# Moving the state updates within an attention unit, with the states' place on VectorE, the loads and the first tail moves changed

**Trace summary.** How to read it: one execution, slowest core, us unless ns; L and a number is a source line. 1 busy time by engine, 2 the same in 40 slices (tenths; PEclk the granted TensorE clock), 3 DMA queues, 4 the chain that set the end, 5 groups by cost and what they waited for, 6 DMA issues and landing times.

```text
span 711.0 us, 14575 instructions
## 1 busy us (share of the span) xinstructions
PE 699.2 (98%) x5731; PEld 596.4 (84%) x5731; DVE 337.8 (48%) x797; ACT 174.2 (24%) x306; POOL 201.0 (28%) x256
## 2 busy tenths in 40 slices
PE   8899999999999999999999999999999999999998
PEld 5699999999998888888888888888878888788886
DVE  6876676767422233141314142432465455645454
ACT  1231111111133111231111321213342324422232
POOL 8797565545434000350000420003500003400000
PEclk9999999999999999999999999999999999999999
DMA  8836643444154000140000320001400002001011
GB/s 227 233 116 191 204 113 101 129 134 121 38 183 130 0 0 0 44 133 0 0 0 0 88 88 0 0 0 37 140 1 1 0 0 66 22 1 44 1 43 44
DMA packets 26398, 47.53 MB, mean 67 GB/s; under 512 B 4160, under 2 KB 15728, under 8 KB 26224
## 3 DMA queue, kind: packets, MB, share of 16 engines
q1 hardware_dynamic: 26352, 46.89, 22.4%
HBM read 43.31 MB, written 2.38 MB: 64 GB/s over the span
## 4 chain that ended last, share of the span: by engine, by line
PE 95%; DVE 3%; ACT 1%; issue 1%; POOL 0%; DVEq 0%
PE psW L806 11%; PE psW L808 10%; PE psW L807 10%; PE psH L806 8%; PE psH L807 8%; PE psH L808 8%; PE psA L808 6%; PE psA L807 6%; PE psA L806 6%; PE psY L863 4%; PE psY L808 4%; PE psY L806 4%; PE psY L807 4%; PE psA L839 4%; PE psY L875 1%; PE psY L850 1%
## 5 line engine op out<-in xcount | busy, mean ns | idle before, releaser
L407 POOL TENSOR_TENSOR w_lo<-raw,w_hi 128x768 fp32r<-128x768 f32 x48 | 90.2, 1894 | 351.7 <-ACT w_hi L699 351.7
L806 PE MATMUL psW<-h_hi,w_hi 128*128 128x512 f32 (+1 forms) x384 | 138.2, 360 | 1.9 <-DVE h_lo L668 1.9
L808 PE MATMUL psW<-h_hi,w_lo 128*128 128x512 f32 (+1 forms) x384 | 134.1, 349 | 0.0
L807 PE MATMUL psW<-h_lo,w_hi 128*128 128x512 f32 (+1 forms) x384 | 134.0, 349 | 0.0
L806 PE MATMUL psH<-x,w_hi 128*128 (+1 forms) x324 | 111.3, 344 | 0.0
L807 PE MATMUL psH<-x,w_hi 128*128 (+1 forms) x324 | 110.8, 342 | 0.0
L808 PE MATMUL psH<-x,w_lo 128*128 (+1 forms) x324 | 110.7, 342 | 0.0
L806 PEld LDWEIGHTS psW<-h_hi,w_hi 128*128 128x128 f32 x384 | 72.3, 188 | 15.0 <-issue 2.7
L808 PEld LDWEIGHTS psW<-h_hi,w_lo 128*128 128x128 f32 x384 | 72.4, 188 | 9.4
L807 PEld LDWEIGHTS psW<-h_lo,w_hi 128*128 128x128 f32 x384 | 72.4, 188 | 9.2
L628 DVE SCALAR_TENSOR_TENSOR h_lo<-psA,h_hi 128x512 fp32r<-128x512 f32 x36 | 24.9, 692 | 102.1 <-ACT h_hi L721 102.1
(11 more groups left out here) (112 smaller groups left out, 1014.5 us busy)
## 6 DMA issues: line engine op xcount, KB each, us to landing
raw<-in_w_units SPq DMA_DIRECT2D x48, 384.0 KB, 3.1
arena<-in_rows SPq DMA_DIRECT2D x20, 288.0 KB, 2.8
arena<-in_v_l SPq DMA_DIRECT2D x20, 240.0 KB, 3.6
arena<-p_scratch SPq DMA_DIRECT2D x1, 2304.0 KB, 8.6
out<-acc SPq DMA_DIRECT2D x9, 256.0 KB, 2.1
arena<-in_k_t SPq DMA_DIRECT2D x20, 112.0 KB, 2.0
arena<-in_r_t SPq DMA_DIRECT2D x20, 112.0 KB, 2.5
arena<-in_rows SPq DMA_DIRECT2D x40, 48.0 KB, 2.8
```

The lines of the kernel that those rows point to most:

```text
L407: nc.gpsimd.tensor_tensor(w_lo[:, f, :], raw[:, f % RAW, :], w_hi[:, f, :].bitcast(F32), ALU.subtract).then_inc(w_done, 1)
L806: pe.matmul(o, a_hi, b_hi, start=start, stop=False, skip_group_check=True)
L807: pe.matmul(o, a_hi, b_lo, start=False, stop=False, skip_group_check=True)
L808: return pe.matmul(o, a_lo, b_hi, start=False, stop=stop, skip_group_check=True)
```

**Starting point.**

| | before |
|---|---|
| time, median of 3 runs (lowest, highest) | 712.81 us (712.61, 714.34) |
| profiled execution: its own time, span | 712.83 us, 711.0 us |
| busy in the span: TensorE, VectorE, ScalarE, GpSimd | 98%, 48%, 24%, 28% |
| TensorE busy from 0 to 10, 10 to 20, 20 to 30, 30 to 40, 40 to 50 us | 8.39, 7.97, 8.18, 9.42, 10.00 us |
| GpSimd busy in the same | 7.96, 8.73, 7.27, 9.15, 9.79 us |
| VectorE busy in the same | 5.64, 7.90, 7.77, 8.77, 6.12 us |
| start of the local matmuls (L850) of units 0 to 5 | 12.86, 19.33, 25.54, 32.61, 39.01, 47.11 us |
| VectorE in a unit: masks, states, queries, dots, keys | 0.89 to 1.07, 1.1, 1.07, 0.54, 1.06 us |
| VectorE: low part of a unit's output in one piece, in two | 0.42, 0.86 us |
| keep-warm matmuls, 320 + 160 columns; 256 columns | 1.08 us; 0.70 us |
| GpSimd: two value products; their sum; low part of one weight unit | 0.97 us; 0.59 us; 1.8 us |

**Reference program.**

```python
batch, n_heads, seq, head_dim = (2, 8, 768, 48)
def _attn_ref(r, k, v, w, u):
    state = np.zeros((B, H, D, D))
    for t in range(S):
        kt, vt, rt = (k[:, :, t], v[:, :, t], r[:, :, t])
        cur = np.einsum('bhd,bhe->bhde', u[None] * kt, vt)
        y[:, :, t] = np.einsum('bhd,bhde->bhe', rt, state + cur)
        state = w[None, :, :, None] * state + np.einsum('bhd,bhe->bhde', kt, vt)

def _moe_ref(x, domain_probs, w1, w2):      # N, D, E, F = (1536, 384, 4, 1024)
    p = domain_probs / (domain_probs.sum(-1, keepdims=True) + 1e-09)
    for e in range(E):
        h = np.maximum(x @ w1[e], 0.0)
        out += p[:, e:e + 1] * (h @ w2[e])

def _moe2_ref(x, w_in, w_out):              # d_ff = 2048
    h = x @ w_in
    g = np.where(h > 0.0, h, np.exp(np.minimum(h, 0.0)) - 1.0)
    return g @ w_out
```

**Patch.** TensorE's `update` moves out of the dense steps: in the first four units it comes first and no longer waits for the evacuation, since its sums go to `psW2` (later `psA`) alone and not to `psY`; from unit 4 on it stands between the local and the output matmuls. The matmuls with carried states form a function of their own, behind the outputs of both chunks, each waiting for just the state that it reads; the scores of the next unit wait for all states of this one. On VectorE the states come behind the low step of the first dense step, ahead of the second low step and the dots, and keys and queries are made two units ahead. For units 0 to 5 the two products of the local term are added by TensorE (four fp32 matmuls in place of two transposes), so GpSimd leaves out their sum. Units 1 and 2 are evacuated in one piece, the first tile's tails are moved by ScalarE's queue behind the third evacuation, the rows of a unit are loaded ahead of the next unit's keys, and two of three keep-warm matmuls a unit are gone.

```diff
--- before.py
+++ after.py
@@ -55,6 +55,7 @@
 TABLES = 2 + SC.bit_length() - 1
 MOVES = 2 * KT * 16
 EARLY = 6
+ADDED_BY_PE = 6
 WHI_AT = [2, 3, 3, 4, 4, 5, 5, 6]
 WLO_UNIT = [3, 4, 4, 5, 5, 6, 6, 7]
 assert D <= HP and KT * (HP - D) == D and THIRDS * TW == S and LW <= 512 and TW + 2 * D <= 512 and LW + 2 * D <= 512
@@ -134,8 +135,7 @@
         ks = sb("ks", [P, 2, 2, D2])
         rk = sb("rk", [P, 2, 2, D2])
         q = sb("q", [P, 2, 2, 2])
-        vv = sb("vv", [P, 2, 2, D2])
-        vq = sb("vq", [P, 2, 2, 2, HP])
+        vv = sb("vv", [P, 2, 2, 2, 2, HP])
         am = sb("am", [P, 2, LW])
         st = sb("st", [DP, GP, PARTS + 1, D])
         dpn = sb("dpn", [P, TOK // P, E])
@@ -255,7 +255,7 @@
 
         def heads_of(u):
 
-            split = 0 < u < GP or u % GP == GP - 1
+            split = u % GP == GP - 1
             return [slice(0, D), slice(HP, DP)] if split else [slice(0, DP)]
 
         def x_unit(k, u, rows):
@@ -263,13 +263,20 @@
             t, qq = divmod(u, GP)
             return x3[rows, k, :] if qq == 0 else x[rows, k, qq - 1, t * TW:(t + 1) * TW]
 
+        def tails(t):
+
+            part = HP - D
+            return [(x[HP * hd + D:HP * (hd + 1), :, g, t * TW:(t + 1) * TW].bitcast(F32),
+                     x3[HP * hd + part * g:HP * hd + part * (g + 1), :, :].bitcast(F32))
+                    for hd in range(2) for g in range(KT)]
+
         def y_unit(rows):
             return psY[rows, 0:TW]
 
         def added(u, i):
 
             c, odd = divmod(i, 2)
-            bank, at = (psY, TW) if not odd else (psW2[0], 0) if u <= LAG else (psA[0], LW)
+            bank, at = (psW2[odd], 0) if u <= LAG else (psA[odd], LW)
             return bank[:, at + c * D:at + (c + 1) * D]
 
         def x2_tile(k, t):
@@ -308,7 +315,7 @@
             def load_nat(v):
                 b, old = home(v), before(v)
                 if old is not None:
-                    sp.wait_ge(vq_done, old + 1)
+                    sp.wait_ge(vv_done, 2 * old + 2)
                     sp.wait_ge(u_mm, old + 1)
                 sp.dma_start(nat[b][:, 0:NOW, :].rearrange("p a s -> p (a s)"), nat_rows[v]).then_inc(nat_in[b], 16)
                 for p in range(0, P, SC):
@@ -323,13 +330,9 @@
 
             def move_tail(t):
 
-                part = HP - D
-                sp.wait_ge(xlo_done, GP * t + (GP - 1 if t else 1))
-                for hd in range(2):
-                    for g in range(KT):
-                        rows = slice(HP * hd + part * g, HP * hd + part * (g + 1))
-                        sp.dma_start(x[HP * hd + D:HP * (hd + 1), :, g, t * TW:(t + 1) * TW].bitcast(F32),
-                                     x3[rows, :, :].bitcast(F32)).then_inc(moved, 16)
+                sp.wait_ge(xlo_done, GP * t + GP - 1)
+                for to, rows in tails(t):
+                    sp.dma_start(to, rows).then_inc(moved, 16)
 
             sp.dma_start(wc[:, :], w_t).then_inc(w_in, 16)
             load_rk(0)
@@ -363,11 +366,11 @@
             after = {6: [6], 7: [7], 9: [8, 9], 10: [10, 11]}
             for k in range(4, NU):
                 if k >= EARLY:
+                    load_nat(k)
                     if k + 1 < NU:
                         load_rk(k + 1)
-                    load_nat(k)
                     load_vl(k)
-                if k % GP == 0:
+                if k % GP == 0 and k > GP:
                     move_tail(k // GP - 1)
                 for f in after.get(k, []):
                     load_weights(f)
@@ -383,7 +386,7 @@
                         "(o r) t -> o (r t)", o=1).broadcast_to([P, TOK])).then_inc(pb0_in, 16)
             move_tail(TG - 1)
             sp.wait_ge(o_mm, NA)
-            sp.wait_ge(vq_done, NU)
+            sp.wait_ge(vv_done, 2 * NU)
             sp.dma_start(pb, p_scratch[TOK // P:, :].rearrange("(o r) t -> o (r t)", o=1).broadcast_to(
                 [P, (E - 1) * TOK])).then_inc(pb_in, 16)
             for f in range(RAW, U8):
@@ -441,19 +444,18 @@
             def values(v):
                 b = v % 2
                 wait(pool, q_done, v + 1)
+                if v >= 2:
+                    wait(pool, o_mm, 2 * v - 2)
                 for a in range(2):
                     nc.gpsimd.tensor_tensor(
-                        vv[:, a, :, :].rearrange("p c (h d) -> p (c h) d", d=D),
+                        vv[:, b, a, :, :, 0:D].rearrange("p c h d -> p (c h) d"),
                         rows(V_BEFORE if a else V_NOW, home(v)).rearrange("p c (h d) -> p (c h) d", d=D),
                         q[:, a, :, :].rearrange("p c h -> p (c h)").unsqueeze(2).broadcast_to([P, 4, D]),
                         ALU.mult).then_inc(vv_done, 1)
-                wait(pool, vv_done, 2 * v + 2)
-                if v >= 2:
-                    wait(pool, o_mm, 2 * v - 2)
-                nc.gpsimd.tensor_tensor(vq[:, b, :, :, 0:D].rearrange("p c h d -> p (c h) d"),
-                                        vv[:, 0, :, :].rearrange("p c (h d) -> p (c h) d", d=D),
-                                        vv[:, 1, :, :].rearrange("p c (h d) -> p (c h) d", d=D),
-                                        ALU.add).then_inc(vq_done, 1)
+                if v >= ADDED_BY_PE:
+                    wait(pool, vv_done, 2 * v + 2)
+                    now, old = [vv[:, b, a, :, :, 0:D].rearrange("p c h d -> p (c h) d") for a in range(2)]
+                    nc.gpsimd.tensor_tensor(now, now, old, ALU.add).then_inc(vq_done, 1)
 
             for b in range(EARLY):
                 for p in range(0, P, SC):
@@ -580,7 +582,7 @@
                 nc.vector.tensor_tensor(to[:, 2, :], psW2[1][:, 0:TW], p, ALU.mult).then_inc(w0_free, 1)
 
             nc.vector.memset(am[:, :, :], 0.0).then_inc(warm, 1)
-            nc.vector.memset(vq[:, :, :, :, :], 0.0).then_inc(padded, 1)
+            nc.vector.memset(vv[:, :, :, :, :, D:HP].rearrange("p b a c h d -> p (b a c h) d"), 0.0).then_inc(padded, 1)
             link(nc.vector.memset(pw[:, :, 0:1], 1.0))
             dve.wait_ge(w_in, 16)
             link(nc.vector.tensor_copy(pw[:, :, 1:2], wc[:, :].unsqueeze(2)))
@@ -595,28 +597,39 @@
             queries(0)
             dots(0)
             keys(1)
-            for u in range(KS):
-                if 1 <= u <= NU:
+            queries(1)
+            for u in range(LAG):
+                if u:
+                    evacuate(u - 1)
+                mask(2 * u)
+                mask(2 * u + 1)
+                states(u)
+                if u == 1:
+                    gates()
+                dots(u + 1)
+                keys(u + 2)
+                queries(u + 2)
+            for u in range(LAG, KS):
+                j = 2 * (u - LAG)
+                if u <= NU:
                     evacuate(u - 1)
                 if u < NU:
                     mask(2 * u)
                     mask(2 * u + 1)
-                    states(u)
-                if u + 1 < NU:
-                    queries(u + 1)
                 t, r = divmod(u - LAG - 1, GP)
                 if t >= 0 and r == GP - 1:
                     sums(t)
-                for i in range(2):
-                    j = 2 * (u - LAG) + i
-                    if 0 <= j < JS:
-                        low_step(j)
-                    if i == 0 and u + 1 < NU:
-                        dots(u + 1)
                 if u + 2 < NU:
                     keys(u + 2)
-                if u == 1:
-                    gates()
+                    queries(u + 2)
+                if j < JS:
+                    low_step(j)
+                if u < NU:
+                    states(u)
+                if j < JS:
+                    low_step(j + 1)
+                if u + 1 < NU:
+                    dots(u + 1)
             dve.wait_ge(w0_free, 2 * TG)
             dve.sem_inc(w_free, KT)
 
@@ -741,6 +754,10 @@
             nc.scalar.copy(pn[:, :, :].rearrange("p g (h d) -> p (g h) d", d=D),
                            psH2[0][:, :].rearrange("p (g d) -> p g d", d=HP)[:, :, 0:D]).then_inc(pn_done, 1)
             for u in range(KS):
+                if u == LAG:
+                    act.wait_ge(xlo_done, GP - 1)
+                    for to, rows in tails(0):
+                        act.dma_start(to, rows).then_inc(moved, 16)
                 if 1 <= u <= NU:
                     evacuate(u - 1)
                 if u == 2:
@@ -794,7 +811,7 @@
 
                 flat = am[:, :, :].rearrange("p a n -> p (a n)")
                 for i in range(n):
-                    pe.matmul((psW2[0], psY, psA[0])[i % 3][:, :], flat[:, 0:P], flat[:, 0:512], start=True, stop=True)
+                    pe.matmul((psW2 + psA)[i][:, :], flat[:, 0:P], flat[:, 0:512], start=True, stop=True)
 
             def keep_warm(n):
 
@@ -810,11 +827,8 @@
             def update(u):
 
                 pe.wait_ge(ks_done, u + 1)
-                if u >= 1:
-                    pe.wait_ge(st_done, states_to(u - 1))
-                    pe.wait_ge(xlo_done, u)
                 if u > LAG:
```

(70 more changed lines are left out.)

**Effect.** About level: a run takes 0.41% less time than it did.

The changed kernel took 709.66 us (median of 10 runs, 706.13 to 711.06) against 712.64 us before (10 runs, 711.15 to 714.34): ratio 0.9959, 95% interval 0.9944 to 0.9974. It is faster by 3.0 us (0.41%), where 6.9 us had been forecast. The profiled execution took 709.6 us, its span is 707.8 us.

The account below looks back on a forecast made before the run. TensorE's own stream was taken to bound the attention stage from about 45 to 208 us, with outside pacing in the first four units. Terms: -6 + 1.1 - 2 = -6.9 us, giving 705.9 us, range 702.0 to 710.5.

Parts of the forecast that it names:

- the update's price: Among dense matmuls from unit 4 on: an update costs 0.51 us of TensorE, only about 0.2 us its own matmuls.
- the update's new place: Steady part: moving the update next to the other small matmuls saves 0.3 us in each of 20 units, 6 us.
- late states as the way to a slower kernel: States hold carried matmuls 0.5 us a unit, ScalarE's issues the first dense step 3 us: about 717 us; slower 0.06.
- the cost of the switch: Update between dense groups: 0.51 us there, about 0.2 us next to the other small matmuls, so 0.3 us saved a unit.
- the four fp32 matmuls in place of two transposes: Units 4 and 5: four matmuls at 0.22 us replace transposes of 0.31 us, +0.55 us each, +1.1 us together.
- the start: Up to unit 4: ready about 3 us earlier, about 1 us given back by the first tile's tails, net -2 us.
- TensorE never waits from 45 to 208 us: Attention stage, from about 45 us to 208 us: TensorE never waits, so only its own stream's length counts.
- GpSimd keeps up: GpSimd, 98% busy around 45 us, loses 0.59 us a unit for six units, so it should keep up.

**Why the prediction was right about the update's price and wrong about the sum.**

The forecast was 705.9 us, 6.9 us less than before, in a range of 702.0 to 710.5 us. Measured were 709.66 us, inside the range, but only 3.0 us (0.41%) less than before.

- **The main cause of the measured outcome.** From unit 4 on, moving the update of the states from the dense matmuls to the other small ones saves 0.34 us in each unit, and 3.6 us of that is given back, nearly all of it in five units in which the states are late. They are late because VectorE now makes the keys and queries for the unit after next in front of the states, and those keys wait for a DMA: 24.0 us of waits in 14 places, none before. In unit 12 the states began at 103.67 us, 1.3 us after the outputs had begun, and local matmuls to scores took 2.95 us; with keys and queries made behind the states the same unit took 1.98 us. With keys and queries put behind the states, and nothing else changed, the kernel took 706.3 us instead of 709.66 (2.6 us less if each is taken against the kernel before as timed beside it, 711.86 and 712.64 us), and the stretch from unit 7 to unit 23 took 124.01 us instead of 127.63.
- **The step that failed.** The prediction let the update's new place save 0.3 us in each of 20 units, 6 us, with nothing set against it. It took it for granted that VectorE, idle about a third of that stage, would do the states in time, and never asked what the instructions now standing in front of the states wait for. It named late states as the way to a slower kernel, with 0.5 us a unit for all units, but blamed the low step and the late update. With the keys out of the way, the same low step and the same update place hold nothing. What it cost was 0.7 to 1.0 us in each of four units and 0.2 us in a fifth, where a load came late. The runs are spread from 706.13 to 711.06 us with the keys in front (10 runs) and from 705.07 to 706.66 us with them behind (4 runs). That loads land at other times in other runs may be a part of that; it is not shown, and the granted clock differs too: its mean was 1.000 in the fastest of the ten runs and 0.994 in the slowest.
- **Right: the cost of the switch.** An update among dense matmuls costs 0.51 us of TensorE; forecast was 0.2 us next to the small ones, and the trace has 0.18 us more from local to scores (2.10 us in unit 6 against 1.92 us before). With the update put back among the dense steps the intervals went from 7.76 to 8.10 us and the time from 706.3 to 711.65 us. The Trainium skill, "TensorEngine Tiling (Array Packing)", Key Properties, says that changing the tiling mode drains TensorE. This trace agrees in that the switch costs time: with two switches fewer a unit 0.33 us were saved. It doesn't show the drain itself.
- **Right in size, near enough: the four fp32 matmuls in place of two transposes.** Forecast +0.55 us in each of units 4 and 5. They start 0.22 us apart and their group took 0.98 us (36.96 to 37.94) against 0.31 us, so +0.67 us; the intervals of these units were 8.44 us, 0.68 us above 7.76.
- **Right in sum by luck: the start.** Forecast 3 us earlier less 1 us for the tails, 2 us; measured, unit 4's local matmuls started 2.05 us earlier. But unit 3's started 4.83 us earlier (27.78 against 32.61): unit 0's did by 1.23 us, which the forecast didn't have, and three intervals shrank from 6.46, 6.21 and 7.07 us to 4.96, 5.43 and 5.76 us. And 2.8 us, not 1 us, were given back by unit 4: ScalarE's six issues took 4.4 us and TensorE waited 2.1 us for the tails. The two errors of 1.8 us cancelled. In the three other profiled runs, whose edits begin at unit 4 or later, unit 4's local matmuls began at 37.18 to 38.10 us instead of 36.96, each with a lower clock ahead of it, so 2.05 us is the best of four. The kernel before had a low clock in this part too (0.50 from 14 to 16 us, where it was 1.00 after the change); what share of the gain that is was not measured.
- **Not quite right: TensorE never waits from 45 to 208 us.** It waited once before the change, 0.5 us for a mask, and the interval behind unit 7 took 8.63 us. With keys and queries behind the states it took 7.81 us, so this wait is a part of what the stretch gained.
- **Not quite right: GpSimd keeps up.** It did except once. The low part of the eighth weight unit was done at 60.70 us and the dense step that needs it began at 60.76, so the interval from unit 6 to 7 took 8.09 us, about 0.3 us above the others; with keys and queries behind it was 8.11 us as well.

Sum by the trace, in spans: -2.05 to unit 4; from there -2.10 + 0.68 - 0.07 = -1.49; and +0.34 behind unit 23's local matmuls, where its own update now stands (this is 0.2 us of it: with the update back among the dense steps the last stretch was 518.11 us instead of 518.29). That is -3.2 us, and 711.0 - 707.8 = 3.2 us.

**What to carry to other kernels.**

VectorE worked through its instructions in order (the states began at 103.67 us behind keys, queries and a low step, with their input there at about 102.6), so a consumer on the path to the end inherits every wait in front of it. Before work is moved behind other work on an engine with much idle time, list the semaphores of what now stands ahead, those of loads above all. Keep what waits for a load behind what the busiest engine waits for, unless it is itself more urgent. And a view of waits can hide most of the loss: it shows a single wait of 0.3 us, in unit 12, where that unit alone lost 1.0 us, and none in the four other units that lost time. So compare the intervals between equal instructions of equal units.

**What the runs showed of the hardware that was not expected.**

- Two load orders on one queue differ by about as much as the whole change: with the keys' load first the kernel took 713.0 us, with the rows first 709.66 us, and 2.7 us of the difference lie in the stretch from unit 7 to unit 23; the rest goes with a lower clock at the start. The queue stood still for 52.6 us while its next load waited for GpSimd, and GpSimd waited 52.6 us for rows behind that load. The kernel before had the same circle at no visible cost, so look at such an order again when another engine's order is changed.
- A longer wait of TensorE ahead of the dense part was followed by a lower clock. With keys and queries behind the states, TensorE waited 2.9 us for the tails (2.1 us after the change, where the clock stayed at 1.00). With the update back among the dense steps as well it waited 2.4 us, and the clock was 0.50 from 34 to 36 us. Stretches of the run with keys and queries behind (us: busy time of TensorE, of weight loads, VectorE, ScalarE and GpSimd, then the granted clock, DMA share and GB/s):

```profile
32.00:34.00 2.00, 0.18 (x1) 0.19 (x2) 1.28 (x3) 0.00 (x0) 2.00 (x2) 1.00 0.35 97
34.00:36.00 2.00, 2.00 (x12) 2.00 (x12) 0.00 (x0) 0.34 (x1) 2.00 (x5) 0.61 0.98 340
36.00:38.00 2.00, 2.00 (x12) 2.00 (x11) 0.42 (x1) 0.46 (x3) 0.94 (x2) 0.54 0.98 231
38.00:40.00 2.00, 2.00 (x66) 1.88 (x66) 0.86 (x4) 1.42 (x2) 0.00 (x0) 1.00 0.89 331
```

The two first dense steps ran mostly at the lower level of 1.2 GHz and took 37.34 - 33.81 = 3.53 us, against 36.96 - 34.70 = 2.26 us at 2.4 GHz after the change. So this run lost 1.27 us there, more than the 0.9 us by which its dense part had started earlier, and the first tile's tails cost it more than the wait for them.
